# TensorE transposes the identity into a free bank during its waits

### What is the reference?

```python
# attention: B, H, S, D = 4, 8, 768, 48
mag = sqrt(a_re**2 + a_im**2)
scale = minimum(mag, 0.999) / (mag + 1e-6)
for t in range(S):
    S_re, S_im = (ar*S_re - ai*S_im) + outer(k_t, v_t), ar*S_im + ai*S_re
    y[:, :, t] = einsum('bhd,bhde->bhe', q[:, :, t], S_re)
# expert layer 1: x [3072, 384], 8 experts, F = 1024
expert_idx = argmax(normed(x) @ normed(emb).T / tau)
for e in range(8):
    out[mask] = gate_w[mask, None] * (maximum(x[mask] @ w1[e], 0) @ w2[e])
# expert layer 2: only rows with x @ w_skip > 0, by argmax(x @ w_gate)
out = x.copy(); out[compute] = x + gate * (maximum(x @ w1[e], 0) @ w2[e])
```

### What does the change do?

A helper `keep_busy(to, count)` transposes the 128 x 128 identity `count` times into the first 128 columns of a bank. It is called four times in the program: 14 times one transpose as soon as half of the first `lm` is there, ahead of the first log sums; 12 between the log sums and the angle sums; and in each of the two expert layers 36 after the first part of the list has landed, ahead of `rows_in(0, 0)`, and 8 behind it.

```diff
+            def keep_busy(to, count):
+
+                for _ in range(count):
+                    t.transpose(to[:, 0:P], ident[:, :], ident[:, :])
+
+            pe.wait_ge(s_lm, 1)
+            keep_busy(T[1], 14)
             for b in range(B):
                 log_sum(0, b)
+            keep_busy(T[1], 12)
             for b in range(B):
                 angle_sum(0, b)
...
+                pe.wait_ge(s_list[m], 16)
+                keep_busy(DN[0], 36)
                 rows_in(0, 0)
+                keep_busy(DN[0], 8)
                 with pe.Fori(0, NS + 1, 2) as t_:
```

### What does the profiler show before the change?

One profiled execution on the slowest core, in us unless ns is written; L12 is line 12 of the kernel. 1 busy time (PEld: TensorE's weight loads), 2 busy tenths in 40 slices (PEclk: granted clock), 3 DMA queues, 4 the chain that ended last, 5 costly groups with the idle time before them and its releaser, 6 DMA issues.

```text
span 816.8 us, 15830 instructions
## 1 busy us (share of the span) xinstructions
PE 673.6 (82%) x4754; PEld 614.5 (75%) x4754; DVE 491.9 (60%) x1169; ACT 405.1 (50%) x747; POOL 282.4 (35%) x315
## 2 busy tenths in 40 slices
PE   1678878989999991689999998989970799999993
PEld 0466766878888881678899998989860699899883
DVE  5664576977787655354584664836624566667570
ACT  6765678785856420353463543625520444456350
POOL 4303123241404143221435425342126345355421
PEclk9889799998989985689999999999995799999997
DMA  8331443433232602242533325334113155565520
GB/s 287 101 117 41 127 147 107 130 108 91 81 80 80 196 33 66 84 125 92 185 105 136 128 87 191 97 137 155 43 64 113 33 186 172 171 201 186 191 90 20
DMA packets 68580, 97.61 MB, mean 119 GB/s; under 512 B 28194, under 2 KB 51244, under 8 KB 68524
## 3 DMA queue, kind: packets, MB, share of 16 engines
q1 hardware_dynamic: 58028, 82.06, 30.9%
q0 software_dynamic: 10496, 14.84, 5.6%
HBM read 86.79 MB, written 21.04 MB: 132 GB/s over the span
## 4 chain that ended last, share of the span: by engine, by line
PE 64%; ACT 10%; DVE 9%; issue 9%; DMA 3%; another core or an unknown queue 2%; POOL 2%; POOLq 0%; SPq 0%; DVEq 0%; ACTq 0%
PE bank L1788 8%; PE bank L1790 7%; PE bank L1789 7%; PE bank L1805 4%; PE bank L1807 4%; PE bank L1806 4%; PE bank L1821 3%; PE bank L1633 3%; PE bank L1650 3%; PE bank L1823 3%; PE bank L1822 3%; PE bank L1619 3%; PE bank L1835 2%; PE bank L1776 2%
## 5 line engine op out<-in xcount | busy, mean ns | idle before, releaser
L1788 PE MATMUL bank<-xh,w1h 128*128 128x256 f32 (+3 forms) x384 | 126.8, 330 | 14.1 <-issue 8.0
L938 ACT ACTIVATE hh<-bank 128x256 fp32r<-128x256 f32 (+3 forms) x128 | 57.8, 451 | 149.7 <-PE bank L1790 137.9
L1789 PE MATMUL bank<-xh,w1l 128*128 128x256 f32 (+3 forms) x384 | 124.4, 324 | 0.0
L1790 PE MATMUL bank<-xl,w1h 128*128 128x256 f32 (+3 forms) x384 | 124.0, 323 | 0.0
L1367 DVE SCALAR_TENSOR_TENSOR hl<-bank,hh 128x256 fp32r<-128x256 f32 (+3 forms) x128 | 64.8, 506 | 78.0 <-ACT hh L938 57.0
L620 POOL DMA_INDIRECT out<-yg,idx_o x64 | 68.7, 1073 | 92.9 <-DVE yg L1428 50.0
L1788 PEld LDWEIGHTS bank<-xh,w1h 128*128 128x128 f32 x384 | 75.1, 195 | 20.2 <-issue 18.4
L1789 PEld LDWEIGHTS bank<-xh,w1l 128*128 128x128 f32 x384 | 75.4, 196 | 1.0
L1790 PEld LDWEIGHTS bank<-xl,w1h 128*128 128x128 f32 x384 | 75.2, 196 | 1.1
L1200 DVE TENSOR_TENSOR w2l<-raw,w2h 128x384 fp32r<-128x384 f32 x128 | 70.7, 553 | 0.0
L548 POOL TENSOR_TENSOR qk_t<-qk_t,ep 128x384 f32<-128x384 f32 x24 | 26.1, 1088 | 126.4 <-ACT em L750 100.5
(11 more groups left out here) (230 smaller groups left out, 1657.6 us busy)
## 6 DMA issues: line engine op xcount, KB each, us to landing
raw<-in_moe_w SPq DMA_DIRECT2D x32, 1536.0 KB, 7.4
a_t<-in_a SPq DMA_DIRECT2D x24, 384.0 KB, 3.8
qk_t<-in_qk SPq DMA_DIRECT2D x24, 384.0 KB, 3.3
x_a<-ysb SPq DMA_DIRECT2D x24, 196.0 KB, 1.9
vt<-in_v SPq DMA_DIRECT2D x24, 192.0 KB, 3.3
list<-nobody SPq DMA_DIRECT2D x2, 1536.0 KB, 9.0
out<-yg,idx_o POOLq DMA_INDIRECT x64
xg<-x_a,idx_g POOLq DMA_INDIRECT x32
```

What stands on the lines that cost most here:

```text
L938: a_.activation(hh[:, f, 0:n], U[f % 3][:, 0:n], ACT.Relu).then_inc(s_hh[m], 1)
L1788: t.matmul(U[f % 3][:, 0:n], wh, xh[:, k_, 0:n], start=k_ == 0, stop=False)
L1789: t.matmul(U[f % 3][:, 0:n], wl, xh[:, k_, 0:n], start=False, stop=False)
L1790: i = t.matmul(U[f % 3][:, 0:n], wh, xl[:, k_, 0:n], start=False, stop=k_ == KC - 1)
```

### How fast was the old version?

| | before |
|---|---|
| median of 3 runs | 817.84 us (813.47 to 818.64) |
| profiled execution | 818.45 us, span 816.8 us |
| TensorE matmuls busy | 673.6 us, 82% of the span |
| VectorE busy | 491.9 us, 60% |
| ScalarE busy | 405.1 us, 50% |
| mean granted TensorE clock | 0.917 |
| chain that ended last | TensorE 64%, ScalarE 10%, VectorE 9%, issue 9% |

### Faster or slower?

Change in run time: +10.6%.

The changed kernel takes 907.86 us (898.91 to 914.88, ten runs) where the kernel before takes 818.86 us (813.47 to 825.47, ten runs); the ratio is 1.106, with a 95% interval of 1.101 to 1.111. The forecast was 814.0 us.

A forecast was written before the change was run, and what follows sets the result against it. It took the first matmuls after TensorE's idle stretches to run at half pace on a low clock. Gains of 1.2, 1.7 and 2.1 us made 5 us, cut to 4 us by later waits: 814.0 us, between 808.5 and 818.5 us.

The forecast's parts named there:

- that the added transposes cost nothing if they end before the data come: All four places: the 114 added transposes run in TensorE's waits, 0.24 us each cold, half that warm, at no cost.
- The strongest way to a slower kernel: Second expert layer: clock drops in each gap, 36 cold transposes (8.5 us) hold the rows back 2 us; time 819.5 us.
- The first stage: Log and angle sums: exponentials start 0.6 us earlier, a 0.4 us gap goes, angle sums give 0.6 us sometimes; gain 1.2 us.
- The first layer: First expert layer: faster row transposes and 13 matmuls give 2.9 us, counted as 1.7 us because the clock may drop.
- The second layer: Second expert layer: 0.7 us plus 20 times 0.09 us, less 0.4 us of delay; gain 2.1 us.
- The net of the transposes: Whole kernel: of 5 us gained at the three places some is lost later, leaving 4 us.
- a loss of 1 us in all: After the gains: later waits for weights and VectorE take some of the 5 us, leaving 4 us.

### Why was the prediction wrong?

**The main cause.** It forecast 814.0 us, and the kernel took 907.86. The loss is the position of the first expert layer's loop in TensorE's program. The 70 transposes ahead of it are 140 instructions; they move a loop of 1696 so that, by an estimate of its start from the times of the fetches, it lies across eight blocks of 256 instructions instead of seven, and it is loaded anew on each of its eight passes: 96 packets of 16 KB on the instruction queue instead of 30. TensorE stood idle 75 us longer in this layer, in pauses without a releaser ahead of the first and second kind of product of the groups, and its products took some 14 us longer at a lower granted clock (0.88 instead of 0.96). With the kernel before untouched but for 138 instructions that are skipped, so that the loop begins at the changed kernel's place, the time was 915.35 us beside 815.64 us without them. With the whole change and 114 skipped instructions, which bring the loop to the same place in a block as before, it was 813.38 us beside the same 815.64 us of the kernel before. Moved by 40 and by 256 executed idle instructions, the kernel before took 813.77 and 824.81 us, without loading the loop anew.

**The step that failed: that the added transposes cost nothing if they end before the data come.** The forecast counted their run time, which is indeed mostly in waits, and put at nothing the room that they take in the program; that term measured 89 us. What could have warned: the page of before shows 30 packets of instructions in the whole execution, and the built program is 30.8 blocks of 256, so each block was loaded once and the loop, 6.6 blocks long, stayed on the engine. How much further it could be moved no row said. The Trainium skill, page "Runtime: NRT & Kernel Launch", section "Instruction fetch mechanics", says that instructions are refilled in blocks of 16 KiB (256 instructions) and that TensorE has room for 2048. The trace agrees on the block (16 KB a packet, 30 packets for 30.8 blocks of 256); as to the room, a loop across seven blocks was kept here, and one across eight, which is 2048 instructions, was not. The same section of the Trainium skill says that a taken branch whose target is not in the current window of two pages waits for a fetch of it. By that the kernel before, whose loop jumps back over more than six blocks, would have fetched on every pass as well; its trace has no packet of instructions for TensorE from 375 to 600 us, in the passes behind the first, and the measurement decides. Set beside the loop's 1696 instructions, the size of the room would have been the rival to name; its price, pauses of 5.7 to 11.1 us at the start of each pass behind the first, stood in no row of before.

**The strongest way to a slower kernel, put at 819.5 us: missed the cause.** It was that the clock drops again in each gap, and the second layer's 36 transposes, all at half pace (8.5 us), hold the rows back 2 us. So it looked for a loss only in the transposes' own time. In the changed kernel these 36 took 7.06 us and held the rows back by 1.2 us at most; with the loop brought back to its place by skipped instructions they took 5.86 us, the rows came 1.24 us after them, and they held nothing back.

**The first stage, forecast to gain 1.2 us: right in mechanism and about in size.** The pieces from here on are read from the whole change with the loop brought back to its place by the skipped instructions. The first sums take 3.11 us instead of 4.42, the angle sums start at 25.47 us instead of 26.47 and take 4.54 us instead of 5.49, and the first transposes of the recurrence start at 31.71 us instead of 33.34: 1.6 us.

**The first layer, forecast to gain 1.7 us: too much.** The nine transposes of the rows take 1.19 us instead of 2.17, as forecast, but from the start of the rows to the first product it is 3.39 us instead of 4.13, so 0.7 us. The forecast warned that the 36 transposes could end 3 us ahead of the rows, long enough for the clock to drop, and counted about half of the gain. They ended 3.6 us ahead; the clock did not drop in that gap, but fell after the rows had been transposed. The products ran at half pace for about 4.4 us, as before (4.3 us).

**The second layer, forecast to gain 2.1 us: the clock came as forecast, the time only in part.** The rows take 0.87 us instead of 1.53, and all products are at full pace from the first (0.28 us each instead of 0.41). But from the rows to the first product with the second weights (`w2`) it is 14.26 us instead of 15.43, so 1.2 us: the wait for VectorE's split weights there is 2.38 us instead of 1.75, which takes a part back. The forecast had named this only as a loss of 1 us in all.

**The net of the transposes, forecast at 4 us.** With the placement undone the ratio was 0.997, between 0.991 and 1.002: about 2 us. That is compatible with the three pieces (3.5 us, less what later waits take), with the forecast 4 us and with no gain at all.

### What carries over to other kernels?

Before adding instructions to an engine that runs a long loop, count the loop in instructions and in blocks of 256. If it comes near the seven blocks that were kept here, even code that is skipped, and that stands well ahead of the loop, can cost 12% (the 138 skipped instructions, ratio 1.122). Large "issue" waits at the same lines on every pass, together with packets on an instruction queue inside the loop, are the sign; a skipped filler that brings the loop back to its place tells it from the change's own cost in one run. Such a filler is a test more than a cure. A shorter loop was not tried in the first layer, but the second layer's, 1257 instructions by the same count, was loaded only once in every one of these kernels.

### What did the runs show of the hardware that was not expected?

- A loop of 1696 TensorE instructions was kept whole when moved by 0, 40 or 256 instructions (30 to 32 packets on q8 in all), and fetched on every pass when moved by 140, by transposes, executed waits or skipped waits alike (96 packets each). In the changed kernel the pauses ahead of the first product of a group were 5.7 to 11.1 us from the second pass on. After them the clock was also lower for a time: 0.82 from 417 to 429 us.
- An instruction that holds two waits on a semaphore long set still took about 0.10 us on TensorE: 116 of them made 12.03 us between the embedding's transposes and the next matmul, and 140 made 14.63 us.
- The granted clock stayed at 1.00 through 3.6 us of idleness (325.3 to 328.9 us) and for the first rows after it, and fell to 0.52 only in the window from 330 us, with TensorE at work again. Here the work at the end of a pause found a fast clock that then went.
